# Where the next tile's narrow products stand in TensorE's stream: a two-layer expert loop on one Trainium2 core

## The chip, the cores and the metric

The kernel runs on one core of one Trainium2 chip. The metric is the device time of one execution in microseconds. The profile is one further execution, recorded by the hardware profiler.

## What is computed

Three stages follow one another: a chunked attention with memory keys, a soft mixture of experts whose experts see 32 slots, and a hard mixture of experts, in which each of 3,072 tokens goes to one of eight experts. The change lies in the last.

```python
def _moe2_ref(x, w_gate, w_output_gate, w1, w2):
    N, D = x.shape                       # 3072, 512
    E = w_gate.shape[1]                  # 8
    logits = x @ w_gate
    e_idx = np.argmax(logits, axis=1)
    ...
    for e in range(E):
        mask = e_idx == e
        ...
        h = np.maximum(x[mask] @ w1[e], 0.0)      # 512 -> 1024
        ye = h @ w2[e]                            # 1024 -> 512
        out[mask] = gate_w[mask, None] * eom[mask, e, None] * ye
```

The input `x` of this stage is itself `c @ slot_out`, where `c` has 32 columns. So `x @ w1[e]` is `c @ (slot_out @ w1[e])`, and the kernel computes `G[e] = slot_out @ w1[e]` once for each expert (the products that the code calls `hidden`); the first layer of a tile then contracts over 32 rows only.

## The kernel before

All data are float32. The tokens are sorted by expert into 31 tiles (`NR`) of 128 rows, each of one expert. A loop on TensorE goes over the tiles; one step of it is `step2(j, ...)`.

For a tile there are these products on TensorE:
- the **turn** (L858), a transpose of the tile's 32 columns of `c`, repeated four times, so that they lie in all four groups of 32 partitions (`c_t`);
- the **narrow products** of the first layer (`layer1`, L867): eight of them, each with 32 rows of contraction, 128 columns of weights and 128 rows of tokens. `r` from 0 to 3 picks one of four row groups of the array and one of the PSUM banks 0 to 3; `cc` from 0 to 1 picks half of the bank. They give the tile's 1,024 hidden values;
- the **wide products** of the second layer (L883): eight (`KF`) of 128 by 128 by 512, summed in bank 4 or 5.

A float32 product shows in the trace as two pairs of instructions, a weight load (LDWEIGHTS, under PEld) and a pass (MATMUL, under PE). So eight products are 16 of each.

The loop is staggered. Step `j` holds the wide products of tile `j`, the narrow ones of tile `j + 1` and the turn of tile `j + 2`, which stands in the middle of the wide products. The three first steps are each followed by one expert's `hidden` products (L814, 16 products with 32 weight columns each), for the experts whose weights come late. The steps 0 to 5 and 28 to 30 are written out, those between are a hardware loop of two steps. The last step has no narrow products.

The order on each engine is that of the code; semaphores join the engines:
- VectorE: `relu2(j)` (L1130) takes the narrow products' four banks out to `h_t` with a maximum against zero, four instructions of 128x256. It waits for `l1_made`, and the tile's wide products wait for it (`relu2_made`). Ahead of `relu2(j + 1)` in its queue stands `spread(j + 2)` (L1138), the copy that repeats the gathered rows of `c` four times; it waits for a gather.
- ScalarE: `pick` (L1292) copies the tile's expert's `G` into one of two places (`g_sel`), `ct_copy` (L1277) brings the turned rows out of PSUM to `c_t`, and `evacuate` (L1284) scales the tile's result by the gate.
- GpSimd: the scattered store of a tile (L570) and the gather of the rows four tiles ahead (L564).
- At the head of a step TensorE's sequencer reads the tile's expert from memory (`value_load`, L873), from which the address of the wide products' moving side follows.

Of the kernel before, what the change touches and what calls it, by code (L numbers as in the profile page):

```python
# [24 lines left out]
def build(nc, q, k, v, mem_k, mem_v, phi, w1m, w2m, w_gate, w_ogate, w1, w2, out, rows_dram, g_dram):  # L25
# [10 lines left out]
    DM = H * D  # L36
    KD = DM // 128
    E, _, F = w1m.shape
    KF = F // 128
    NS = phi.shape[1]  # L40
# [40 lines left out]
    with ExitStack() as ctx:  # L81
# [3 lines left out]
        def sem(name):  # L85
            return ctx.enter_context(nc.semaphore(name))
# [204 lines left out]
        g_picked = sem("g_picked")  # L291
        c_out = sem("c_out")
        c_in = [sem(f"c_in{i}") for i in range(CR)]
        l1_made = sem("l1_made")
        relu2_made = sem("relu2_made")
# [3 lines left out]
        ct_copied = sem("ct_copied")  # L299
# [287 lines left out]
        def _(pe):  # L587
# [121 lines left out]
            for c in range(KD):  # L709
                ins = mm(bank[1][:, c * NS:(c + 1) * NS], slot_acc[:, c * 128:(c + 1) * 128], fold_w[:, 0, :], start=True, stop=True)  # L710
# [65 lines left out]
            for i in range(NT // 4):  # L776
                ins = nc.tensor.transpose(bank[i // 4][:, (i % 4) * TQ:(i % 4 + 1) * TQ],
                                          combine[:, 4 * i:4 * i + 4, :].rearrange("p t s -> p (t s)"), ident[0:TQ, 0:TQ])
# [7 lines left out]
            for c in range(KD):  # L786
                ins = mm(bank[2][:, c * NS:(c + 1) * NS], out_parts[:, 0, c * 128:(c + 1) * 128], fold[:, :], start=True, stop=True)
# [4 lines left out]
            for c in range(KD):  # L792
                ins = mm(bank[7][:, 0:2 * E], slot_out_4[:, c].rearrange("p r s -> p (r s)"), gates[:, c, :],
                         start=(c == 0), stop=(c == KD - 1))
# [5 lines left out]
            for i in range(NT // 4):  # L800
                ins = mm(bank[6][0:TQ, i * 64:(i + 1) * 64], combine_t[:, i, :],
                         gate_blocks[:].rearrange("p r e -> p (r e)"), start=True, stop=True)
# [51 lines left out]
            def turn(j, par, more):  # L854
                pe.wait_ge(c_spread, j + 1)
                if more:
                    pe.wait_ge(ct_copied, j)
                nc.tensor.transpose(bank[6][:, 0:TR], c_rep[:, par].rearrange("p r s -> p (r s)"), ident[:, :]).then_inc(c_turned, 1)  # L858

            def layer1(j, par, more):  # L860
                pe.wait_ge(ct_copied, j + 1)
                pe.wait_ge(g_picked, j + 1)
                if more:
                    pe.wait_ge(relu2_made, j)
                for cc in range(2):
                    for r in range(4):
                        ins = mm(bank[r][:, cc * 128:(cc + 1) * 128], g_sel[32 * r:32 * r + NS, par, cc * 128:(cc + 1) * 128],  # L867
                                 c_t[32 * r:32 * r + NS, :], start=True, stop=True)
                ins.then_inc(l1_made, 1)

            def step2(j, par, more, do_l1, do_turn):

                e = pe.value_load(tile_expert[0:1, bass.ds(j, 1)], min_val=0, max_val=E - 1)  # L873
                if do_l1:
                    layer1(j + 1, 1 - par, True)
                pe.wait_ge(relu2_made, j + 1)
                if more:
                    pe.wait_ge(out_ready, j - 1)
                pe.wait_ge(w2_ready, e + 1)
                for f in range(KF):  # L880
                    if f == KF // 2 and do_turn:
                        turn(j + 2, par, True)
                    ins = mm(bank[4 + par][:, :], h_t[:, par, f * 128:(f + 1) * 128],  # L883
                             w2_all[:, bass.ds(e * SEG + f * DM, DM)], start=(f == 0), stop=(f == KF - 1))
                ins.then_inc(l2_made, 1)

            pe.wait_ge(tiles_known, 1)
            turn(0, 0, False)
            layer1(0, 0, False)
            turn(1, 1, True)  # L890
            pe.wait_ge(g_copied, EARLY_G + 1)
            for j in range(ONE_BY_ONE):
                step2(j, j % 2, j >= 2, True, True)
                if EARLY_G + 1 + j < E:
                    hidden(EARLY_G + 1 + j)
            with pe.Fori(ONE_BY_ONE // 2, (NR - 3) // 2) as i:
                for par in range(2):
                    step2(i * 2 + par, par, True, True, True)
            for j in range(NR - 3, NR):
                step2(j, j % 2, True, j + 1 < NR, j + 2 < NR)  # L900
# [434 lines left out]
```

## Time and profile before

| | |
|---|---|
| time before, median of 3 runs | 512.98 us (510.75 to 513.69) |
| profiled execution, its own time | 508.47 us |
| its span, first to last instruction | 506.3 us |
| mean granted TensorE clock | 0.988 |
| PE (TensorE) busy | 458.3 us, 91% |
| PEld (weight loads) busy | 266.9 us, 53% |
| VectorE / ScalarE / GpSimd busy | 218.3 / 168.9 / 191.0 us |

A busy time is the union of an engine's instructions in the trace. Weight loads overlap with passes and are listed apart. The loop over the tiles fills the span from 249.10 us to its end.

### The profile page before, as it was taken

Reading aid. Unit: us, or ns where it says so; the run is one execution under the profiler, and the core shown is the slowest. Engines: PE = TensorE matmul, PEld = TensorE weight load, DVE = VectorE, ACT = ScalarE, POOL = GpSimd, SP = SyncE. Lnnn points to the kernel's source line nnn. Section 1 sums busy time; section 2 is a strip of 40 time slices with the busy share of each in tenths; the row PEclk is TensorE's granted clock in tenths of the full one; section 3 lists DMA queues with packets and bytes.
Section 4 is the critical chain, followed back from the end, with each engine's and each line's share of the span. In section 5 each row is a group of like instructions: output and inputs, shape, how many; then the busy total and the mean of one; then the engine's idle time right before and its main releaser. Section 6 shows DMA issues by size and latency. Waiting matters only on the chain.

```text
span 506.3 us, 11074 instructions
## 1 busy us (share of the span) xinstructions
PE 458.3 (91%) x3804; PEld 266.9 (53%) x3805; DVE 218.3 (43%) x904; ACT 168.9 (33%) x391; POOL 191.0 (38%) x153
## 2 busy tenths in 40 slices
PE   3789999999997899886799999999999999999992
PEld 2677787787785533463444444444444444444440
DVE  1798988988988351058311221212212122122110
ACT  1477777777776410103111121111111211122110
POOL 2587887877877110004111313213223132231210
PEclk9999999999999999998899999999999999999997
DMA  9899999999999888999999773011011010100000
GB/s 153 156 267 199 259 275 211 258 274 203 258 279 286 323 280 315 436 425 413 422 389 388 288 278 141 28 38 45 22 44 43 23 44 22 44 22 3 1 1 0
DMA packets 98981, 95.64 MB, mean 189 GB/s; under 512 B 86968, under 2 KB 87464, under 8 KB 96264
## 3 DMA queue, kind: packets, MB, share of 16 engines
q1 hardware_dynamic: 94328, 73.38, 52.3%
q10 hardware_dynamic: 1008, 14.68, 7.4%
q0 software_dynamic: 3616, 7.20, 4.3%
q8 instruction: 18, 0.29, 0.2%
q14 instruction: 11, 0.09, 0.1%
HBM read 88.56 MB, written 8.52 MB: 192 GB/s over the span
## 4 chain that ended last, share of the span: by engine, by line
PE 61%; POOL 18%; issue 7%; DMA 7%; DVE 3%; ACT 2%; SPq 1%; POOLq 0%; ACTq 0%; DVEq 0%
PE bank L883 43%; POOL arena L536 9%; POOL arena L531 8%; DMA arena<-in_moe_w_dram 5%; PE bank L867 4%; PE bank L670 2%; PE bank L602 2%; DMA arena<-rows_scratch,tok_sorted 1%; PE bank L617 1%; PE bank L814 1%; PE bank L687 1%; PE bank L680 1%; PE bank L757 1%; DMA arena<-in_q_dram 1%; PE bank L647 1%
## 5 line engine op out<-in xcount | busy, mean ns | idle before, releaser
L883 PE MATMUL bank<-arena 128*128 x496 | 225.3, 601 | 0.0
L883 PEld LDWEIGHTS bank<-arena 128*128 128x128 f32 x496 | 90.0, 191 | 103.2 <-issue 99.7
L570 POOL DMA_INDIRECT out_dram<-arena,tok_sorted x31 | 31.4, 1013 | 190.0 <-ACT arena L1284 190.0
L1130 DVE TENSOR_SCALAR arena<-bank 128x256 f32<-128x256 f32 x124 | 43.9, 416 | 85.5 <-PE bank L867 85.5
L531 POOL TENSOR_TENSOR arena<-arena,row_inv 96x1024 f32<-96x1024 f32 x32 | 60.6, 1893 | 29.4 <-DVE row_inv L953 29.4
L536 POOL TENSOR_TENSOR arena<-arena,row_max 96x1024 f32<-96x1024 f32 x32 | 60.6, 1893 | 12.3 <-DVE row_max L960 12.3
L960 DVE CUSTOM_DVE_ANT_0 arena<-bank,masks 96x128 f32<-96x128 f32 x256 | 55.0, 277 | 9.3 <-PE bank L602 9.3
L1284 ACT ACTIVATE arena<-bank,gate_sorted 128x512 f32<-128x512 f32 x31 | 21.3, 687 | 103.6 <-PE bank L883 103.6
L1138 DVE COPY arena<-arena 128x128 f32<-128x128 f32 x31 | 7.0, 226 | 104.0 <-DMA arena<-rows_scratch,tok_sorted 104.0
L1277 ACT COPY arena<-bank 128x128 f32<-128x128 f32 x31 | 8.2, 265 | 102.8 <-PE bank L858 102.8
L602 PE MATMUL bank<-arena 64*96 64x128 f32 x512 | 38.5, 293 | 4.4 <-ACT arena L1183 4.4
L1157 ACT ACTIVATE arena<-arena 96x1024 f32<-96x1024 f32 x32 | 33.9, 1059 | 20.1 <-POOL arena L536 19.4
L979 DVE TENSOR_REDUCE row_sum<-arena 96x8 f32<-96x1024 f32 x32 | 38.6, 1205 | 0.0
L670 PE MATMUL bank<-shared,arena 128*64 128x96 f32 x512 | 28.2, 251 | 11.3 <-ACT shared L1167 7.6
L602 PEld LDWEIGHTS bank<-arena 64*96 64x96 f32 x512 | 31.2, 170 | 13.2 <-ACT arena L1183 5.6
L564 POOL DMA_INDIRECT arena<-rows_scratch,tok_sorted x31 | 31.2, 1006 | 14.0 <-issue 9.1
L670 PEld LDWEIGHTS bank<-shared,arena 128*64 128x64 f32 x512 | 22.8, 136 | 18.0 <-issue 18.0
L867 PEld LDWEIGHTS bank<-arena 32*128 32x128 f32 x496 | 17.0, 188 | 22.7 <-issue 21.0
L617 PE MATMUL bank<-ident,arena 96*128 96x96 f32 x256 | 28.2, 253 | 0.2 <-POOL arena L531 0.2
L974 DVE COPY arena<-bank 96x512 f32<-96x512 f32 x32 | 21.8, 682 | 12.6 <-PE bank L647 12.6
L617 PEld LDWEIGHTS bank<-ident,arena 96*128 96x128 f32 x256 | 22.4, 141 | 4.8 <-POOL arena L531 0.4
L627 PE MATMUL bank<-ident,arena 96*128 96x96 f32 (+2 forms) x128 | 17.7, 265 | 7.5 <-DMA arena<-in_q_dram 7.5
(172 smaller groups left out, 463.5 us busy)
## 6 DMA issues: line engine op xcount, KB each, us to landing
arena<-in_moe_w_dram SPq DMA_DIRECT2D x18, 2048.0 KB, 10.0
arena<-in_moe_w_dram ACTq DMA_DIRECT2D x7, 2048.0 KB, 9.5
arena<-in_moe_w_dram SPq DMA_DIRECT2D x24, 512.0 KB, 7.8
arena<-in_v_dram SPq DMA_DIRECT2D x32, 240.0 KB
arena<-in_q_dram SPq DMA_DIRECT2D x32, 192.0 KB, 4.6
arena<-in_k_dram SPq DMA_DIRECT2D x20, 192.0 KB, 4.2
arena<-in_moe_w_dram SPq DMA_DIRECT2D x2, 1024.0 KB, 8.4
arena<-in_k_dram SPq DMA_DIRECT2D x4, 240.0 KB
```

The source lines that it names most:

```text
L531: g.tensor_tensor(probs[:, t % 4], probs[:, t % 4], row_inv[:, t % 2, :].unsqueeze(2).to_broadcast([TQ, H, NK]), ALU.mult).then_inc(p_norm ...
L536: g.tensor_tensor(probs[:, t % 4], probs[:, t % 4], row_max[:, t % 2, :].unsqueeze(2).to_broadcast([TQ, H, NK]), ALU.subtract).then_inc(sh ...
L570: pool.indirect_dma_start(out=out, out_offset=bass.IndirectOffsetOnAxis(ap=tok_sorted[:, j:j + 1].bitcast(U32), axis=0), in_=o_sb[:, j % 2 ...
L602: ins = mm(bank[2 + h % 2][0:TQ, (h // 2) * NK:(h // 2 + 1) * NK], q_t[lo:lo + D, (j - 1) % 2, h // 2, :], k_t[lo:lo + D, (j - 1) % 2, h / ...
L617: ins = nc.tensor.transpose(bank[4 + h // 4][:, (h % 4) * TQ:(h % 4 + 1) * TQ], probs[:, (j - 4) % 4, h, :], ident[0:TQ, 0:TQ])
L670: ins = mm(bank[6][lo:lo + D, (h // 2) * TQ:(h // 2 + 1) * TQ], v_in[:, (j - 4) % KQV, h * D:(h + 1) * D], p_t[:, (j - 4) % 2, h, :], star ...
L867: ins = mm(bank[r][:, cc * 128:(cc + 1) * 128], g_sel[32 * r:32 * r + NS, par, cc * 128:(cc + 1) * 128], c_t[32 * r:32 * r + NS, :], start ...
L883: ins = mm(bank[4 + par][:, :], h_t[:, par, f * 128:(f + 1) * 128], w2_all[:, bass.ds(e * SEG + f * DM, DM)], start=(f == 0), stop=(f == K ...
L960: ins = vec.tensor_tensor_reduce(out=probs[:, (j - 1) % 4, h, :], in0=bank[2 + h % 2][0:TQ, (h // 2) * NK:(h // 2 + 1) * NK], in1=masks[:, ...
L979: vec.tensor_reduce(row_sum[:, j % 2, :], probs[:, (j - 2) % 4], AX.X, ALU.add).then_inc(row_summed, 1)
L1130: ins = vec.tensor_scalar(h_t[:, j % 2, 2 * r * 128:(2 * r + 2) * 128], bank[r][:, 0:256], 0.0, None, ALU.max)
L1157: sc.activation(probs[:, (j - 2) % 4], probs[:, (j - 2) % 4], ACT.Exp).then_inc(exped, 1)
```

## The change

The narrow products of the next tile no longer stand at the head of a step. Of the eight, the four with `cc = 0` come behind the first wide product and the four with `cc = 1` behind the third. `layer1` takes a tuple of the halves that it is to issue: with half 0 go the waits, with half 1 the increment of `l1_made`. The turn stays where it was, ahead of the fifth wide product. The one call of `layer1` ahead of the loop still issues all eight together.

```diff
-            def layer1(j, par, more):
-                pe.wait_ge(ct_copied, j + 1)
-                pe.wait_ge(g_picked, j + 1)
-                if more:
-                    pe.wait_ge(relu2_made, j)
-                for cc in range(2):
+            def layer1(j, par, more, ccs):
+                if 0 in ccs:
+                    pe.wait_ge(ct_copied, j + 1)
+                    pe.wait_ge(g_picked, j + 1)
+                    if more:
+                        pe.wait_ge(relu2_made, j)
+                for cc in ccs:
                     for r in range(4):
                         ins = mm(bank[r][:, cc * 128:(cc + 1) * 128], g_sel[32 * r:32 * r + NS, par, cc * 128:(cc + 1) * 128],
                                  c_t[32 * r:32 * r + NS, :], start=True, stop=True)
-                ins.then_inc(l1_made, 1)
+                if 1 in ccs:
+                    ins.then_inc(l1_made, 1)
 
             def step2(j, par, more, do_l1, do_turn):
 
                 e = pe.value_load(tile_expert[0:1, bass.ds(j, 1)], min_val=0, max_val=E - 1)
-                if do_l1:
-                    layer1(j + 1, 1 - par, True)
                 pe.wait_ge(relu2_made, j + 1)
                 if more:
                     pe.wait_ge(out_ready, j - 1)
                 pe.wait_ge(w2_ready, e + 1)
                 for f in range(KF):
+                    if f in (1, 3) and do_l1:
+                        layer1(j + 1, 1 - par, True, (f // 2,))
                     if f == KF // 2 and do_turn:
                         turn(j + 2, par, True)
...
-            layer1(0, 0, False)
+            layer1(0, 0, False, (0, 1))
```

The order of TensorE's instructions at the head of a step in the hardware loop, before. L867 are the narrow products, L883 the wide ones, L858 is the turn; an ISA row computes an address.

```order
L873 ISA x2
L861 REGISTER_ALU
L864 REGISTER_ALU [waits g_picked,ct_copied]
L867 MATMUL bank<-arena 128x128 [waits relu2_made]
L867 MATMUL bank<-arena 128x128 x7
L878 REGISTER_ALU [waits relu2_made]
L879 REGISTER_ALU [waits out_ready]
L883 ISA [waits w2_ready]
L883 MATMUL bank<-arena 128x512
L883 ISA
L883 MATMUL bank<-arena 128x512
```

The same place after, up to the turn (L868 are now the narrow products, L885 the wide ones).

```order
L878 REGISTER_ALU [waits relu2_made]
L879 REGISTER_ALU [waits out_ready]
L885 ISA [waits w2_ready]
L885 MATMUL bank<-arena 128x512
L862 REGISTER_ALU
L868 MATMUL bank<-arena 128x128 [waits relu2_made,g_picked,ct_copied]
L868 MATMUL bank<-arena 128x128 x3
L885 ISA
L885 MATMUL bank<-arena 128x512
L885 ISA
L885 MATMUL bank<-arena 128x512
L868 MATMUL bank<-arena 128x128 x4
```

One run of eight narrow products became two runs of four, each with a wide product ahead of it and another behind.

The end of step 0 and the head of step 1 on TensorE, before, where the products of `hidden` (L814) stand between two tiles:

```order
L883 MATMUL bank<-arena 128x512
L814 MATMUL bank<-arena,slot_out_t 32x256 [waits g_copied,matrix_in5]
L814 MATMUL bank<-arena,slot_out_t 32x256 x15
L873 TENSOR_LOAD tile_expert
L873 ISA x2
L867 MATMUL bank<-arena 128x128 [waits relu2_made,g_picked,ct_copied]
L867 MATMUL bank<-arena 128x128 x7
L879 REGISTER_ALU [waits relu2_made]
L883 ISA [waits w2_ready]
L883 MATMUL bank<-arena 128x512
```

And after:

```order
L885 MATMUL bank<-arena 128x512
L814 MATMUL bank<-arena,slot_out_t 32x256 [waits g_copied,matrix_in5]
L814 MATMUL bank<-arena,slot_out_t 32x256 x15
L875 TENSOR_LOAD tile_expert
L875 ISA x2
L879 REGISTER_ALU [waits relu2_made]
L885 ISA [waits w2_ready]
L885 MATMUL bank<-arena 128x512
L868 MATMUL bank<-arena 128x128 [waits relu2_made,g_picked,ct_copied]
L868 MATMUL bank<-arena 128x128 x3
```

Here a wide product now follows the products of `hidden` directly, and the narrow ones come behind it. On the other engines the order is unchanged.

## Rows read from the trace of the kernel before

**Rows 1.** The page: TensorE's busy time, and its 40 slices.

```profile
PE 458.3 (91%) x3804; PEld 266.9 (53%) x3805; DVE 218.3 (43%) x904; ACT 168.9 (33%) x391; POOL 191.0 (38%) x153
...
PE   3789999999997899886799999999999999999992
```

**Rows 2.** Stretches: us, busy of PE, PEld, DVE, ACT, POOL, PEclk, DMA share, GB/s.

```profile
248.10:251.50 3.40, 3.40 (x19) 1.95 (x20) 1.55 (x5) 0.01 (x1) 0.00 (x0) 0.50 1.03 434
286.55:466.70 180.15, 180.15 (x760) 81.79 (x760) 37.79 (x115) 31.19 (x69) 45.73 (x46) 1.00 0.19 66
```

**Rows 3.** Waits from 240 us on: total us, times, longest.

```profile
ACT arena L1284 <- PE bank L883: 103.6, 31, 7.0
...
PEld bank L883 <- issue: 99.7, 408, 0.5
...
PEld bank L867 <- issue: 21.0, 29, 0.8
...
PE bank L867 <- DVE arena L1130: 1.1, 1, 1.1
```

**Rows 4.** TensorE's passes in order of time, one tile: start us, us, what.

```profile
404.70 3.70 PE L883 MATMUL bank<-arena 128*128 x8
408.24 0.27 PE L858 MATMUL bank<-ident,arena 128*128 128x128 f32 x1
408.34 3.60 PE L883 MATMUL bank<-arena 128*128 x8
411.87 0.73 PE L867 MATMUL bank<-arena 32*128 32x128 f32 x16
412.53 1.98 PE L883 MATMUL bank<-arena 128*128 x4
```

**Rows 5.** The last two tiles in order of time, and loads at their border.

```profile
483.02 14.00 PE L883 MATMUL bank<-arena 128*128 x32
...
490.00 0.19 PEld L883 LDWEIGHTS bank<-arena 128*128 128x128 f32 x1 [0.24 <-issue]
490.42 0.19 PEld L883 LDWEIGHTS bank<-arena 128*128 128x128 f32 x1 [0.24 <-issue]
```

**Rows 6.** Short windows inside the narrow group, and the next wide load but one.

```profile
403.52 0.59 PE L883 MATMUL bank<-arena 128*128 x1
404.04 0.73 PE L867 MATMUL bank<-arena 32*128 32x128 f32 x16
...
404.25 0.51 PE L867 MATMUL bank<-arena 32*128 32x128 f32 x12
...
404.48 0.29 PE L867 MATMUL bank<-arena 32*128 32x128 f32 x4
...
405.23 0.19 PEld L883 LDWEIGHTS bank<-arena 128*128 128x128 f32 x1 [0.24 <-issue]
```

**Rows 7.** Order of time: the weight load of the turn.

```profile
407.81 0.14 PEld L858 LDWEIGHTS bank<-ident,arena 128*128 128x128 f32 x1 [0.24 <-issue]
```

**Rows 8.** Order of time around the hidden products between steps 0 and 1.

```profile
256.94 0.59 PE L883 MATMUL bank<-arena 128*128 x1
...
257.46 1.93 PE L814 MATMUL bank<-arena,slot_out_t 128*32 128x256 f32 x32
...
259.00 0.40 PE L814 MATMUL bank<-arena,slot_out_t 128*32 128x256 f32 x4
...
259.33 0.73 PE L867 MATMUL bank<-arena 32*128 32x128 f32 x16
```

**Rows 9.** Order of time: the narrow products of step 0.

```profile
247.99 1.18 PE L867 MATMUL bank<-arena 32*128 32x128 f32 x16 [1.09 <-DVE arena L1130]
```

**Rows 10.** VectorE and ScalarE in the tile of rows 4.

```profile
404.83 1.42 DVE L1130 TENSOR_SCALAR arena<-bank 128x256 f32<-128x256 f32 x4 [3.01 <-PE bank L867]
...
408.60 0.27 ACT L1277 COPY arena<-bank 128x128 f32<-128x128 f32 x1 [3.36 <-PE bank L858]
...
409.47 0.23 DVE L1138 COPY arena<-arena 128x128 f32<-128x128 f32 x1 [3.22 <-DMA arena<-rows_scratch,tok_sorted]
```

## The prediction

> **What bounds the kernel now.** I read four views, in this order. First the page: TensorE (PE) is busy for 458.3 of the 506.3 us, and its line of slices reads 9 from slice 21 to the last but one [rows 1]. The change touches the last stage, the loop over 31 sorted tiles. There the table of stretches shows PE busy for 180.15 of 180.15 us at a granted clock of 1.00, while VectorE is busy for 37.79, ScalarE for 31.19, GpSimd for 45.73 and the DMA engines for 0.19 of their time [rows 2]. So whatever the change adds to or takes from TensorE's own stream in this stage is added to or taken from the end; the other engines count only if the new order makes TensorE wait for them.
>
> Then the waits: between two wide products, or before narrow ones, the weight loads' side of PE waited for "issue" and for nothing of another engine; the longest wait of a narrow product on another engine is a single one of 1.1 us on VectorE's L1130 [rows 3], and it belongs to the start of the loop [rows 9]. The other engines' large waits, as the 103.6 us of ScalarE's L1284, are waits for PE.
>
> Last the order of time over one tile [rows 4]. From the first wide pass at 404.70 to that of the next tile at 412.53 a tile takes 7.83 us. Eight wide products are 16 passes (two instructions each, x8 ahead of the turn and x8 behind it); the eight narrow ones are also 16 passes, but those stand in four row groups of the array and run four at a time. The unit of a wide pass I take from the tail, where two tiles follow one another with nothing between them: 32 passes from 483.02 take 14.00 us. Less the last one's own 0.59 and 0.10 for a late start (below), 13.31 over 31 is 0.429 us [rows 5]. The loads there come every 0.43 us across the border of the two tiles (16 passes after 483.02, so at 490.0), which costs nothing by itself.
>
> So 16 wide passes are 6.86 us, the turn (L858) takes 0.10 to 0.11 (408.24 to 408.34), and the narrow group takes the rest of 7.83: **0.86 us**. Its inside can be read off [rows 4, 6] (four of the passes start together in each round):
> - the last wide pass before it starts at 403.52, the first narrow one at 404.04: 0.52 instead of 0.43, so 0.09 of nothing;
> - the four rounds start at 404.04, 404.25, halfway and 404.48. A round takes 0.11 (0.23 for two); the first takes 0.21, so its load lies bare for 0.10;
> - from the last round's start to the wide product at 404.70 are 0.22, that is a round and another 0.11 of nothing;
> - the wide pass at 404.70 is followed by the next only at 405.23: 0.53 in place of 0.43, a bare load of 0.10 again.
>
> Together: four rounds of 0.11 are 0.44 us of work, and **each change of tiling (128 rows to 32, 32 to 128) costs 0.20 to 0.21 us**: 0.10 in which the array drains and 0.10 in which the new weights load with nothing over them.
>
> **The change part by part.** Nothing is computed that was not computed before: same passes, same DMAs, same copies. What changes is where TensorE meets the change of tiling. Before, an ordinary tile had two of them (wide to narrow, narrow to wide). After, it has four, as two groups of two rounds each stand inside the wide ones. One group then costs 2 x 0.11 + 2 x 0.205 = 0.63 us, two of them 1.26, against 0.86 before (by the row) or 0.85 (by the parts): **+0.40 to +0.41 us a tile**.
>
> Is it the tiling that is paid for, or the place (the end of a tile, a load that carries a wait)? Three rows speak on it. The turn's load, which waits for a semaphore too, starts at 407.81, one whole pass ahead of its product at 408.24, and hides [rows 7]: it is a 128x128 product like its neighbours. The wide product that follows a narrow group carries no fresh wait and still pays the same 0.20. And the hidden products of L814, which have 32 columns and all rows, also start 0.52 after a wide pass, and the narrow ones after them 0.33 after L814's last round, while its eight rounds are 0.22 apart (259.00 less 257.46, over 7) [rows 8]: again 0.1 of draining. The Trainium skill, "TensorE: Matmul & The Clock Gate", section "Step-by-step: what each phase is for", says that a weight load is pulled ahead of running products when the row groups do not conflict, or when it goes to the background weights. Its first case fits these rows and gives the sum below; by its second, every load here would go ahead and the forecast would be that of rival 4, 500.7 us. The trace speaks for the first, since no load at a change is pulled ahead.
>
> Count of tiles. Thirty steps issue narrow products. Of these 26 are ordinary: 52 changes more. Steps 1, 2 and 3 come behind the hidden products of L814; before, those went to narrow and narrow to wide (two changes), after, they go to wide, and then come four more: three more each, 9 in all. Step 0 begins behind a wait for VectorE (idle until 247.99 [rows 9]) that hid the change into narrow; now wide products begin there, which follow the turn of the same form, and then four changes: I count three more, so 64 in all. 64 x 0.20 = 12.8 us. Step 0 also stands in the only stretch of the loop with the clock at 0.50 of full speed, the lower of its two levels, from 248.1 to 251.5 [rows 2]; there a change costs up to double, for which I add 0.2. **Sum: +13.0 us.**
>
> What could be late next:
> - The first group's waits. Its gathers and copies are those of before: ScalarE's copy of the turned rows (L1277) ended at 408.87, the narrow products wanted it at 411.87 [rows 4, 10]; now they want it one wide product later still. Cost nothing; cover 3 us.
> - VectorE's evictions (L1130). They began 0.33 us behind the last narrow pass's start (404.50 to 404.83) and took 1.42 [rows 6, 10]. Now that pass stands behind three wide products, one whole group and the start of the second: 2.58 + 0.63 + 0.3 = 3.5 us into a tile of 8.24. The next tile's wide products, which need the result, come 4.7 later, of which 1.75 are used: 2.9 us to spare. Without that cover each us too late would be a us a tile. VectorE's spread copy (L1138) stood ahead of these in its queue and ran at 409.47, 4.8 us into a tile, when its rows had landed; it now stands behind the evictions of the same tile and is needed in the next.
> - PE's own sequencer. The read of the tile's expert (L873) used to be followed by the narrow group, now directly by a wide product. No row of the trace prices it in that place but one: in the tail, where the last tile has no narrow products, the read lies between two tiles and the passes go on at 0.43 [rows 5]. Cost nothing.
> - DMA, SyncE and GpSimd queues: nothing moves past them. Each tile's store starts with the tile as before.
>
> **Rivals.**
> 1. *The change of tiling is paid twice as often* (forecast): +13.0 us. Its ends: if only the bare load were paid again and the drain not, 64 x 0.10 = +6.4; if the shorter groups, whose first load has less behind it, cost half a round more each, 60 x 0.055 = 3.3 on top: +16.3. I take the middle, since the entry and the exit show the same 0.2 though their neighbours differ.
> 2. *Slower still*: TensorE also waits, for VectorE's evictions. Decides from 2.9 us of delay in a tile. At half a us a tile over 30 tiles it would be +15 more, 541. Against it: VectorE is busy for a fifth of the stage.
> 3. *No change*: the place and the waits were paid for, and the second group, which carries no wait at all, slips in free: two changes of tiling a tile, as before, 513. Against it: the exit's price without a wait, above.
> 4. *Faster*: inside the wide products the loads of both groups are pulled ahead under running passes, as the turn's is. Then the 0.41 of each of the 30 tiles goes: -12.3 us, 500.7. It decides where a change costs under 0.10 instead of 0.20, since there are twice as many. For it: the turn's load, and the free border in the tail. Against it: turn and wide have one form, and no load of another form is ahead anywhere in the stage. By the Trainium skill's rule on background weights (the same page and section) this would be the outcome.
>
> **How the numbers follow.** The profiled execution took 508.47 us for a span of 506.3; with the sum it becomes 521.5. The median of the runs is 512.98, 4.5 above it (they spread from 510.75 to 513.69), and as the extra time is a fixed count of passes it goes on top of that: **526.0 us**. Chances: the first 0.88, slower still 0.03, no change 0.05, faster 0.04. Its own ends are 519.4 and 529.3; with 1 us for the spread of runs I give 520 to 530.5, which leaves out about 2 in 10. Half a per cent (2.6 us) is about what a measurement of this kernel can tell from no change; all of the first and second lie beyond it: faster 0.04, same 0.05, slower 0.91.
>
> **What would show it.** A tile's period of 8.24 us instead of 7.83 in the order of time; two groups of 8 narrow passes a tile, each starting 0.52 behind the wide pass before it and followed by a wide pass 0.20 behind its last start; the passes of a group in two rounds, 0.21 apart; the first wide pass behind each group 0.53 long. TensorE busy throughout as before, VectorE's evictions starting some 4 us into the tile and done before the tile ends, and the border between tiles at 0.43. The forecast is wrong if narrow loads appear under the wide pass ahead of them (rivals 3 and 4), or if a wide product has a wait for VectorE's evictions ahead of it (rival 2).

## The result, and the profile after

| | before | after |
|---|---|---|
| median | 511.87 us (4 runs, 510.1 to 513.69) | 525.57 us (4 runs, 524.72 to 526.74) |
| profiled execution, its own time | 508.47 us | 526.74 us |
| its span | 506.3 us | 524.6 us |
| PE busy | 458.3 us | 476.9 us |
| PEld busy | 266.9 us | 269.2 us |

The changed kernel is slower: the ratio is 1.0255, with a 95% interval of 1.0216 to 1.0295. On 511.87 us that is 13.1 us (11.1 to 15.1); forecast were 13.0. This ratio and those below are taken over the fast runs of both kernels and are not quotients of the two medians, from which they can differ by some tenths of a per cent.

The table of stretches of the kernel after, with the columns of [rows 2]; the second row is that part of the loop in which every tile is ordinary:

```profile
249.90:256.70 6.80, 5.12 (x29) 2.64 (x29) 1.61 (x6) 0.94 (x3) 0.00 (x0) 0.50 1.02 426
290.72:480.24 189.52, 189.52 (x762) 81.92 (x760) 37.85 (x116) 31.20 (x69) 45.72 (x46) 1.00 0.18 60
```

As in [rows 2], TensorE is busy in all of it, at the full clock. It is 189.52 us for 23 tiles, 8.24 each; before it was 180.15 for 23, 7.83 each. The same 23 tiles are 9.4 us longer and hold the same work.

TensorE's passes in order of time over one tile, after; this answers to [rows 4]. The tile begins at 417.75, with the second of the three passes of the first row:

```profile
417.32 1.45 PE L885 MATMUL bank<-arena 128*128 x3
418.70 0.50 PE L868 MATMUL bank<-arena 32*128 32x128 f32 x8
419.14 1.98 PE L885 MATMUL bank<-arena 128*128 x4
421.05 0.50 PE L868 MATMUL bank<-arena 32*128 32x128 f32 x8
421.49 1.13 PE L885 MATMUL bank<-arena 128*128 x2
422.45 0.27 PE L858 MATMUL bank<-ident,arena 128*128 128x128 f32 x1
422.56 4.46 PE L885 MATMUL bank<-arena 128*128 x10
```

The ten passes from 422.56 on run across the border of two tiles (eight of the one, two of the other) in 4.46 us: less the last one's own 0.59 they start 0.43 apart. So the border is free though the expert is read there. The tilings change four times a tile.

The loads of the same stretch:

```profile
418.70 0.31 PEld L868 LDWEIGHTS bank<-arena 32*128 32x128 f32 x8 [0.76 <-issue]
419.14 0.30 PEld L885 LDWEIGHTS bank<-arena 128*128 128x128 f32 x2
419.67 0.19 PEld L885 LDWEIGHTS bank<-arena 128*128 128x128 f32 x1 [0.24 <-issue]
...
421.05 0.31 PEld L868 LDWEIGHTS bank<-arena 32*128 32x128 f32 x8 [0.76 <-issue]
```

Both groups show what the one of before showed [rows 6]: the narrow loads come with their own passes and not ahead of them, after 0.76 us in which nothing was loaded. Behind a group, the first wide load lies bare: its row (419.14, x2) holds two loads, for the first and the second pass, and the next follows 0.53 after the row's start and not 0.43. The second group carries no wait at all and looks the same as the first. It is so for all 60 groups of the 30 steps; from 249 us on, the table of waits (total us, times, longest) says of their loads:

```profile
PEld bank L868 <- issue: 46.2, 60, 1.5
```

VectorE in this tile, in order of time, which answers to [rows 10]:

```profile
421.62 1.42 DVE L1132 TENSOR_SCALAR arena<-bank 128x256 f32<-128x256 f32 x4 [6.41 <-PE bank L868]
423.22 0.23 DVE L1140 COPY arena<-arena 128x128 f32<-128x128 f32 x1 [0.18 <-DMA arena<-rows_scratch,tok_sorted]
```

The evictions (L1132) begin 0.13 us behind the wide product that follows the second group, and end at 423.04. TensorE goes on without a wait.

### The profile page after: what moved, and what is told of

Its sections match the earlier page's. It is cut to its first block, busy times and chain, and to the rows that moved or that the text cites. A ratio compares the mean times of both kernels' runs of the same rounds, so it can differ in the third digit from the quotient of the medians.

```text
span 524.6 us, 11074 instructions
## 1 busy us (share of the span) xinstructions
PE 476.9 (91%) x3804; PEld 269.2 (51%) x3805; DVE 218.5 (42%) x904; ACT 169.3 (32%) x391; POOL 190.9 (36%) x153
## 4 chain that ended last, share of the span: by engine, by line
PE 60%; POOL 17%; DMA 11%; issue 7%; ACT 2%; SPq 1%; DVE 1%; POOLq 0%; ACTq 0%; DVEq 0%
PE bank L885 43%; DMA arena<-in_moe_w_dram 10%; POOL arena L536 9%; POOL arena L531 8%; PE bank L868 5%; PE bank L670 2%; PE bank L602 2%; PE bank L814 1%; PE bank L617 1%; PE bank L680 1%; DMA arena<-in_q_dram 1%; PE bank L858 1%; PE bank L647 1%; ACT shared L1169 1%; PE bank L733 1%
## 5 line engine op out<-in xcount | busy, mean ns | idle before, releaser
L885 PE MATMUL bank<-arena 128*128 x496 | 234.5, 608 | 1.3 <-DVE arena L1132 1.3
L885 PEld LDWEIGHTS bank<-arena 128*128 128x128 f32 x496 | 87.1, 190 | 92.9 <-issue 85.7
L1132 DVE TENSOR_SCALAR arena<-bank 128x256 f32<-128x256 f32 x124 | 44.0, 417 | 178.6 <-PE bank L868 162.7
L868 PEld LDWEIGHTS bank<-arena 32*128 32x128 f32 x496 | 19.9, 189 | 46.8 <-issue 46.2
L602 PE MATMUL bank<-arena 64*96 64x128 f32 x512 | 39.7, 299 | 4.4 <-ACT arena L1185 4.4
L1159 ACT ACTIVATE arena<-arena 96x1024 f32<-96x1024 f32 x32 | 33.9, 1059 | 18.3 <-POOL arena L536 17.5
L602 PEld LDWEIGHTS bank<-arena 64*96 64x96 f32 x512 | 32.3, 175 | 14.1 <-issue 5.9
L868 PE MATMUL bank<-arena 32*128 32x128 f32 x496 | 31.7, 328 | 0.4 <-ACT arena L1279 0.4
```

The costliest lines, as they stand in the source:

```text
L602: ins = mm(bank[2 + h % 2][0:TQ, (h // 2) * NK:(h // 2 + 1) * NK], q_t[lo:lo + D, (j - 1) % 2, h // 2, :], k_t[lo:lo + D, (j - 1) % 2, h / ...
L1132: ins = vec.tensor_scalar(h_t[:, j % 2, 2 * r * 128:(2 * r + 2) * 128], bank[r][:, 0:256], 0.0, None, ALU.max)
L1159: sc.activation(probs[:, (j - 2) % 4], probs[:, (j - 2) % 4], ACT.Exp).then_inc(exped, 1)
```

## The experiments

The theory was: **each change of tiling costs 0.20 us wherever it stands**, half of it draining, half a bare weight load. Rival A: what costs is that wide sums are interrupted, or the place. Rival B: it costs that a wide product follows the read of the tile's expert directly. All ratios below are against the kernel before, run on the same chip. A "group" is a run of narrow products with nothing between them, and the "period" is the time from one point of a tile to the same point of the next.

**e1: all eight behind the first wide product.** Against the changed kernel:

```diff
-                    if f in (1, 3) and do_l1:
-                        layer1(j + 1, 1 - par, True, (f // 2,))
+                    if f == 1 and do_l1:
+                        layer1(j + 1, 1 - par, True, (0, 1))
```

> All eight narrow products of the next tile stand behind the first wide product, inside the step, in one group. Theory (each change of tiling costs 0.20 us, wherever it stands): two changes a tile as in the kernel before, so its time within 0.5% of it (0 to +1.5 us: only steps 1 to 3 have an additional change), tile period 7.83 us. Rival A (it is the place that costs: narrow products that interrupt a running sum of wide ones): the extra 13 us or at least half of it remain, since the group still interrupts. Rival B (the first wide product directly behind the read of the tile's expert costs): also slower, by up to 13 us.

Measured: 514.8 us against 512.87, ratio 1.0026 (0.999 to 1.0062). Its tile in order of time:

```profile
298.09 2.84 PE L885 MATMUL bank<-arena 128*128 x6
300.77 0.27 PE L858 MATMUL bank<-ident,arena 128*128 128x128 f32 x1
300.88 4.46 PE L885 MATMUL bank<-arena 128*128 x10
305.26 0.73 PE L868 MATMUL bank<-arena 32*128 32x128 f32 x16
305.92 0.70 PE L885 MATMUL bank<-arena 128*128 x1
```

From 298.09 to 305.92 are 7.83 us, the period of before. The narrow products interrupt a wide sum here, and the read of the expert stands directly ahead of a wide product, and neither costs anything. Rivals A and B fall, A for an interruption and B whole.

**e2: four at the head, four behind the third wide product.**

```diff
+                if do_l1:
+                    layer1(j + 1, 1 - par, True, (0,))
                 pe.wait_ge(relu2_made, j + 1)
...
-                    if f in (1, 3) and do_l1:
-                        layer1(j + 1, 1 - par, True, (f // 2,))
+                    if f == 3 and do_l1:
+                        layer1(j + 1, 1 - par, True, (1,))
```

> Four of the narrow products stand at the head of the step as before, the other four behind the third wide product. Theory: four changes of tiling a tile, as in the changed kernel: +0.41 us for 30 tiles, +12 us (+2.4%) over the kernel before, the period 8.24 us. Rival A (interrupting the wide sums costs): one interruption in place of two, so +6 us. Rival B (the read of the expert directly ahead of a wide product costs): no extra at all here, 0 us.

Measured: 526.43 against 512.87, ratio 1.0272 (1.0218 to 1.0327), and a period of 8.24 us:

```profile
293.97 0.50 PE L868 MATMUL bank<-arena 32*128 32x128 f32 x8
294.40 2.84 PE L887 MATMUL bank<-arena 128*128 x6
297.18 0.50 PE L868 MATMUL bank<-arena 32*128 32x128 f32 x8
...
302.21 0.50 PE L868 MATMUL bank<-arena 32*128 32x128 f32 x8
```

With half of the products in their old place the whole loss is there (Rival A gave +6 us, Rival B none). What counts is the number of groups.

**e3 and e4: one product more, of one form or the other.** To the kernel before, in the 22 steps of the hardware loop (e3; e4 has 128 in place of 32 twice). The result of the product is read by nobody.

```diff
+                    if f == 2 and extra:
+                        mm(bank[7][:, 0:128], ident[0:32, :], ident[0:32, :], start=True, stop=True)
```

> The kernel before, and in each of the 22 steps of the hardware loop one product more behind the second wide one, of 32 rows by 128 by 128, into a PSUM bank that nobody reads then. Theory: two passes of 0.107 us and two changes of tiling of 0.205: 0.63 us a step, 13.8 us in all. Rival (the changes of tiling are free, any interruption costs the same): the same as the product with 128 rows.

> The same as e3 with a product of 128 rows by 128 by 128, which has the form of its neighbours. Theory: two passes of 0.107 us and nothing else: 0.21 us a step, 4.7 us in all; the difference to e3 is 22 times two changes, 9.0 us. Rival A (any interruption of the wide sums costs 0.4): 13.8 us as e3.

Measured: e3 527.58 us, ratio 1.0263 (1.0208 to 1.0319); e4 517.86, ratio 1.0099 (1.0069 to 1.0129). The order of time in e3:

```profile
343.63 1.99 PE L885 MATMUL bank<-arena 128*128 x4
345.54 0.48 PE L884 MATMUL bank<-ident 32*128 32x128 f32 x2
345.96 1.98 PE L885 MATMUL bank<-arena 128*128 x4
347.78 0.27 PE L858 MATMUL bank<-ident,arena 128*128 128x128 f32 x1
...
352.07 0.70 PE L885 MATMUL bank<-arena 128*128 x1
```

and in e4:

```profile
338.67 1.99 PE L885 MATMUL bank<-arena 128*128 x4
340.49 0.38 PE L884 MATMUL bank<-ident 128*128 128x128 f32 x2
340.71 1.88 PE L885 MATMUL bank<-arena 128*128 x4
342.43 0.27 PE L858 MATMUL bank<-ident,arena 128*128 128x128 f32 x1
...
346.73 0.70 PE L885 MATMUL bank<-arena 128*128 x1
```

The steps take 8.44 and 8.06 us. Both products have two passes over the same 128 columns; the one that fills all rows costs 8.06 - 7.83 = 0.23, the one with 32 rows 0.61. The 0.38 between them can be read at three places: the extra product starts 1.91 behind the wide ones and not 1.82; it lasts until the next wide one 0.42 and not 0.22, which holds both its own bare load and the second draining; and the wide products behind it need 1.82 until the turn and not 1.72. ("Draining" is the prediction's name for the 0.09 us in which no new pass starts; the trace shows the gap and not what fills it.) A change of tiling is 0.19 us here, with the same two halves as in [rows 6].

**e7 and e8: the same with 32 weight columns.** Each ran once, under the profiler, so they are compared by their traces' steps and not by their times.

```diff
-mm(bank[7][:, 0:128], ident[0:32, :], ident[0:32, :], ...)
+mm(bank[7][0:32, 0:128], ident[0:32, 0:32], ident[0:32, :], ...)      # e7
+mm(bank[7][0:32, 0:128], ident[0:128, 0:32], ident[0:128, :], ...)    # e8
```

> As e3, but the extra product has 32 weight columns in place of 128 (32 rows by 32 columns, 128 moving). Theory, that half of a change is draining and half a bare weight load whose length goes with the columns: the product's own first pass comes earlier by 3/4 of 0.10 us, the wide product behind it still shows its bare load of 0.10; a step of the loop takes 8.37 us in place of e3's 8.44. If the 0.10 is no load but a fixed price, 8.44.

> As e4, but the extra product has 32 weight columns in place of 128, all rows in use. Theory (any change of the array's form is paid for, by columns as by rows): as e7, 8.37 us a step. If only a change of rows is paid for: 8.06 us or less, as e4.

Measured: the steps take 8.36 us in e7 (338.68 to 347.04) and 8.36 in e8 (338.98 to 347.34). e7:

```profile
338.68 1.98 PE L885 MATMUL bank<-arena 128*128 x4
340.60 0.40 PE L884 MATMUL bank<-ident 32*32 32x128 f32 x2
340.93 1.98 PE L885 MATMUL bank<-arena 128*128 x4
342.75 0.27 PE L858 MATMUL bank<-ident,arena 128*128 128x128 f32 x1
```

e8:

```profile
340.89 0.41 PE L884 MATMUL bank<-ident 128*32 128x128 f32 x2
341.23 1.98 PE L885 MATMUL bank<-arena 128*128 x4
```

In e7 the product starts 1.92 behind the wide ones, as in e3, and its own part shrinks from 0.42 to 0.33, while the 1.82 behind it stay. Its own part holds the bare load and the second draining; which of the two shrank, the records of the extra product tell (ns: least, median, most of its 44), first e3, then e7:

```profile
L884 PEld LDWEIGHTS bank<-ident x44: 181/182/185, 311.8 to 489.2; 32*128 32x128 f32 x44
L884 PE MATMUL bank<-ident x44: 270/322/373, 311.8 to 489.3; 32*128 32x128 f32 x44
...
L884 PEld LDWEIGHTS bank<-ident x44: 101/103/105, 307.2 to 482.8; 32*32 32x32 f32 x44
L884 PE MATMUL bank<-ident x44: 267/280/293, 307.2 to 482.9; 32*32 32x128 f32 x44
```

A load became 0.08 us shorter, and so did the longer of the two passes, the one that holds the bare load (0.37 to 0.29); the other stayed at 0.27. Over its fellow the longer pass has 0.10 us with 128 columns and 0.03 with 32. So that half of the price is the load, and goes with the columns of what is loaded. With 32 columns the change into the product costs about 0.12 us, the one out of it 0.19 as before; the step gives the same, 8.36 less 7.83 less two passes of 0.107, or 0.32 for both.

e8 shows that a product with all rows pays too if its columns are fewer: the price is for another form, not for fewer rows. Its load, beside that of e4, which has the form of its neighbours; e4 first:

```profile
340.06 0.19 PEld L884 LDWEIGHTS bank<-ident 128*128 128x128 f32 x1 [0.24 <-issue]
...
340.89 0.14 PEld L884 LDWEIGHTS bank<-ident 128*32 128x32 f32 x2 [0.76 <-issue]
```

In e4 the load starts 0.43 us, a whole wide pass, ahead of its product at 340.49; in e8 it starts with its product at 340.89.

**e6: four groups of two.** `layer1` takes a second tuple with the row groups that it is to issue; its own lines are left out here.

```diff
-                    if f in (1, 3) and do_l1:
-                        layer1(j + 1, 1 - par, True, (f // 2,))
+                    if f in (1, 2, 3, 5) and do_l1:
+                        layer1(j + 1, 1 - par, True, (f // 3,), (2, 3) if f in (2, 5) else (0, 1))
```

> The change carried on: four groups of two narrow products each (two row groups at a time), behind the first, second, third and fifth wide product. Theory: a group is two rounds of 0.11 and two changes of 0.20, 0.62 us, four of them 2.5, so +1.64 us a tile over the kernel before, a period of 9.46 us, +49 us in all (about 561). Rival (a cost for each product or each row group): the cost of a group halves with its products, and the period stays near 8.24.

Measured: 562.48 us against 512.96, ratio 1.101 (1.0953 to 1.1066). Order of time:

```profile
301.30 0.49 PE L868 MATMUL bank<-arena 32*128 32x128 f32 x4
301.72 3.70 PE L885 MATMUL bank<-arena 128*128 x8
305.35 0.49 PE L868 MATMUL bank<-arena 32*128 32x128 f32 x4
...
310.75 0.49 PE L868 MATMUL bank<-arena 32*128 32x128 f32 x4
```

The period is 9.45 us (301.30 to 310.75), 9.46 expected. A group of two products spans 0.49 us, as wide as one of four with its 0.50 above: two products or four, a group has two rounds and pays for two changes. The rival, a price for each product or row group, would have left the period near 8.24.

**e5: the opposite.** The narrow products of two tiles stand together, at the head of every odd step, and the tiles' results go to two halves of the banks 0 to 3. The core of the edit to the kernel before; a second `c_t` lies where `phi_sb` was, and turns, copies, picks and spreads run one tile further ahead, for which a gather now stands ahead of the store in GpSimd's queue. One increment of `l1_made` by two follows the pair, and VectorE starts its evictions then. Only lines of TensorE's part are shown.

```diff
-                        ins = mm(bank[r][:, cc * 128:(cc + 1) * 128], g_sel[...],
-                                  c_t[32 * r:32 * r + NS, :], start=True, stop=True)
+                        ins = mm(bank[r][:, par * 256 + cc * 128:par * 256 + (cc + 1) * 128], g_sel[...],
+                                  c_t[par][32 * r:32 * r + NS, :], start=True, stop=True)
...
-                if do_l1:
-                    layer1(j + 1, 1 - par, True)
+                for d in l1:
+                    layer1(j + d, (par + d) % 2, d == 1, (len(l1) if d == l1[-1] else 0))
...
-                    step2(i * 2 + par, par, True, True, True)
+                    step2(i * 2 + par, par, True, (1, 2) if par else (), (3,))
```

> The opposite of the change: the narrow products of two tiles stand together (16 in one group, at the head of every odd step, into the two halves of the four PSUM banks), so that two tiles have two changes of tiling and not four. Turns, picks and gathers run one tile further ahead for it. Theory: 14 pairs save two changes of 0.205 us each, 5.7 us, -1.1% against the kernel before; two tiles take 15.26 us in place of 15.66. Rival (the changes overlap with something that now comes bare, or an engine that runs a tile further ahead makes TensorE wait): no gain, or slower.

Measured: **507.4 us against 512.96, ratio 0.991 (0.9877 to 0.9942)**, a gain of 0.6 to 1.2%, where 1.1% was expected. Two tiles in order of time:

```profile
297.95 3.70 PE L885 MATMUL bank<-arena 128*128 x8
301.49 0.27 PE L858 MATMUL bank<-ident,arena 128*128 128x128 f32 x1
301.60 7.03 PE L885 MATMUL bank<-arena 128*128 x16
308.47 0.27 PE L858 MATMUL bank<-ident,arena 128*128 128x128 f32 x1
308.58 3.60 PE L885 MATMUL bank<-arena 128*128 x8
312.11 0.73 PE L867 MATMUL bank<-arena 32*128 32x128 f32 x16
312.66 0.62 PE L867 MATMUL bank<-phi_sb,arena 32*128 32x128 f32 x16
313.21 0.70 PE L885 MATMUL bank<-arena 128*128 x1
```

Two tiles take 15.26 us (297.95 to 313.21), 7.63 each, as expected; TensorE is never idle in them. Between the two tiles' narrow products, at 312.66, nothing is lost: the 0.55 us from 312.11 on are four rounds and the one bare load of the group. This kernel is faster than both kernels of the case.

## Why the prediction was right

- *What bounds the kernel.* Held in the loop: PE fills 189.52 of 189.52 us after as 180.15 of 180.15 before.
- *A change of tiling costs 0.20 us, and an ordinary tile gets two more.* Held: period 8.24 us as forecast; 26 tiles at 0.407 are 10.6 us. That it is the form and not the place, which the prediction argued from the turn, the exit and the products of L814, is now shown by e1 (other place, same number of changes: 7.83), e2 (half in the old place: 8.24) and e3 against e4 (same place and size, other form: 0.38 apart).
- *Steps 1 to 3 get three changes more.* Held. From step 0's hidden products to step 1's are 10.30 us after (263.34 to 273.64) and 9.70 before (257.46 to 267.16): 0.60. From step 1's to step 2's it is 0.60 again (273.64 to 283.94, 267.16 to 276.86).
- *Step 0, three changes and some for the slow clock, 0.8 in all.* Somewhat short, and near in part by luck. From the turn ahead of it to its hidden products it is 11.82 us (251.52 to 263.34) in place of 10.88 (246.58 to 257.46), 0.94. Of this, 0.28 arise before its first wide product: the evictions that this product waits for end 1.55 us behind the turn (253.07) and not 1.27 (247.85). From their end on it is 10.27 in place of 9.61, so 0.66 for the three changes. The 0.2 for the clock stood at the wrong place: behind the wait, both executions have 3.4 us of busy TensorE at the lower level (248.1 to 251.5 and 253.31 to 256.70).

```profile
253.31 2.07 PE L885 MATMUL bank<-arena 128*128 x2 [1.32 <-DVE arena L1132]
```

- *Nothing else is late.* Held in the ordinary tiles; the row above is TensorE's only wait for VectorE's evictions in the loop. They begin 3.9 us into the tile (417.75 to 421.62) and end 2.95 before the next, against 3.8 and 2.9 by the prediction's sum. The spread copy fell behind them in its queue and waits 0.18 us for its gather in place of 3.22.
- *The sum.* 10.6 + 1.8 + 0.9 = 13.3 us, and from that turn (251.52, 246.58) to the end of the span are 273.1 in place of 259.8, so 13.3. The two profiled executions differ by 18.3, and the forecast of 521.5 for the profiled one was 5.2 short: the 4.9 that remain lie ahead of 251.52 (246.58 before), where both programs are the same. About 3.1 of them arise in the attention. From L602 at 94.35 to L641 at 105.77 are 11.4 us after, and 8.3 before (93.22 to 101.50); after, TensorE waits there 1.81 us for a transfer of `in_q` and then has a granted clock of 0.51 from 99.7 to 103.1, before it has neither. The medians, over four runs each, carry 13.7, the ratio 13.1; with an interval of 11.1 to 15.1, that forecast and ratio lie 0.1 apart is luck, and the trace's 13.3 is the closer test.
- *The rivals.* "No change" and "faster" needed narrow loads under a wide pass; all 60 groups of narrow loads come behind a stretch without loads. "Slower still" needed 2.9 us of delay at VectorE; in an ordinary tile there was none.

One step of the reasoning was wrong, though the sum does not rest on it. The prediction drew two readings from the Trainium skill ("TensorE: Matmul & The Clock Gate", "Step-by-step: what each phase is for"): a load is pulled ahead when row groups do not conflict, or when it goes to the background weights. It said that the first case fits its rows. That holds for the loads at a change, and not for the others: the wide loads of the tail [rows 5], the turn's [rows 7] and e4's use all 128 rows, as the running pass does, and still run under it; the last two start a whole pass, 0.43 us, ahead of their own. The second case fits those, and not the loads at a change. What sorts every row measured here is the form: a load ran ahead where the running pass had the same rows and columns, and at a change of form (e3, e7, e8, the narrow groups, L814) it did not.

The same page, section "LDWEIGHTS (loading the stationary operand)", lets a load's time go with its columns; for 96 columns fewer its formula gives an estimate of 80 ns. The trace agrees: 182 ns in e3 against 103 in e7. The whole record is longer than the formula's 107 ns for 128 columns; it is the bare part, 0.10 us in e3, that comes near it.

What stays open is the other half of the price, the 0.09 us or so in which no new pass starts before the next load. It was 0.09 to 0.11 for every pair of forms measured here, and no run changed it or showed what fills it.

## What to carry to other kernels

Count the changes of form in TensorE's stream (rows, columns of the weights), not its products. In this float32 kernel, at the full clock and with TensorE as the bound, each change into 128 columns cost about 0.2 us, while a stream of products of one form hid its loads. So packed small products belong together, the more of them in one group the better, even across iterations if a PSUM half and a second buffer are free (e5: -0.9%). Spreading them among wide ones could pay only by filling time in which TensorE waits; no run here tried that, since there was no such time.

## What the runs showed of the hardware that was not expected

- The prediction named the change by its rows (128 to 32 and back). A product with all 128 rows in use and only 32 weight columns pays as well, as e8's expectation had it by then (8.36 us a step, against 8.06 for the full form in e4), and as much as one with 32 rows and 32 columns (e7: 8.36): at 32 columns, the rows made no difference to the price.
- The stretch at the start of the loop with the granted clock at 0.50, the lower of its two levels, was 3.4 us long before [rows 2] and 6.8 us after, 249.90 to 256.70. After, it already took in the group of narrow products ahead of the loop: 16 passes in 1.24 us (at 250.35) in place of 0.73 (at 245.49 before, at the full clock). That is why the evictions behind them, and with them the first wide product, came later. TensorE was idle for 1.7 us of this stretch, 1.3 of them waiting for VectorE. With another start of the stretch, step 0 costs some tenths of a us more or less; this part of the sum cannot be forecast closer than that.
